# Moving ScalarE's keep copies and staged bank copies in the Up stage of a fused attention and two-MLP kernel

**Trace summary.** The page is one execution under the profiler, slowest core; times in us unless marked ns, Lnnn a source line. Parts: engine busy times, 40 slices in busy tenths (PEclk is TensorE's granted clock), DMA queues, the critical chain, the costliest instruction groups (busy, mean ns, idle before and its releaser), DMA issues.

```text
span 788.9 us, 15528 instructions
## 1 busy us (share of the span) xinstructions
PE 781.2 (99%) x6110; PEld 639.4 (81%) x6110; DVE 587.6 (74%) x934; ACT 471.2 (60%) x741; POOL 65.3 (8%) x156
## 2 busy tenths in 40 slices
PE   8999999999999999999999999999999999999998
PEld 5888888888887888888888888888878888888886
DVE  6988989987897897647663336656699698779775
ACT  4768887777864546456664456656744555445543
POOL 1223233322210000000000000000000000000000
PEclk9999999999999999999999999999999999999999
DMA  8845876775859498386755686545923730562002
GB/s 298 310 161 187 251 219 204 210 204 165 256 154 303 165 364 266 101 261 215 281 197 174 214 279 227 188 160 190 394 83 109 269 130 27 172 239 97 27 1 80
DMA packets 80663, 154.42 MB, mean 196 GB/s; under 512 B 6480, under 2 KB 31184, under 8 KB 80592
## 3 DMA queue, kind: packets, MB, share of 16 engines
q1 hardware_dynamic: 80592, 153.45, 58.3%
HBM read 96.80 MB, written 56.62 MB: 194 GB/s over the span
## 4 chain that ended last, share of the span: by engine, by line
PE 86%; DVE 5%; DMA 4%; ACT 2%; issue 2%; SPq 1%; POOL 1%; POOLq 0%; DVEq 0%; ACTq 0%
PE hid_a L823 22%; PE scores_ps L823 19%; PE hid_b L823 19%; PE attn_ps L823 12%; PE probs_ps L823 6%; PE attn_ps L816 3%; DMA g_scratch<-g_out 3%; PE scores_ps L788 3%; PE probs_ps L800 1%; DMA x_scratch<-x_stage 1%; DVE ring_lo L1346 1%; SPq L543 1%; ACT xw_raw L1068 1%; DVE g_blk L1561 0%; DVE lnT L1402 0%
## 5 line engine op out<-in xcount | busy, mean ns | idle before, releaser
L999 ACT ACTIVATE ring_hi<-g_blk 128x512 fp32r<-128x512 f32 x168 | 105.8, 632 | 107.8 <-PE hid_b L823 40.1
L1346 DVE TENSOR_TENSOR ring_lo<-g_blk,ring_hi 128x512 fp32r<-128x512 f32 x168 | 115.7, 689 | 38.0 <-ACT ring_hi L999 34.8
L1207 ACT ACTIVATE g_out<-g_out 128x512 f32<-128x512 f32 x72 | 45.4, 630 | 68.7 <-DVE g_out L1545 36.8
L823 PE MATMUL scores_ps<-x_op_P_hi,w_hi 128*128 128x512 f32 x144 | 56.1, 390 | 0.0
L823 PE MATMUL scores_ps<-x_op_P_lo,w_hi 128*128 128x512 f32 x144 | 56.0, 389 | 0.0
L823 PE MATMUL scores_ps<-x_op_P_hi,w_lo 128*128 128x512 f32 x144 | 56.0, 389 | 0.0
L823 PE MATMUL hid_b<-ring_hi,w_hi 128*128 128x512 f32 x128 | 50.0, 391 | 0.2 <-DVE ring_lo L1346 0.2
L823 PE MATMUL hid_b<-ring_lo,w_hi 128*128 128x512 f32 x128 | 49.8, 389 | 0.0
L823 PE MATMUL hid_b<-ring_hi,w_lo 128*128 128x512 f32 x128 | 49.8, 389 | 0.0
L999 ACT ACTIVATE wide_hi<-ln_blk 128x1024 fp32r<-128x1024 f32 x32 | 33.6, 1060 | 24.0 <-DVE ln_blk L1476 8.3
L1346 DVE TENSOR_TENSOR wide_lo<-ln_blk,wide_hi 128x1024 fp32r<-128x1024 f32 x32 | 38.8, 1220 | 8.3 <-ACT wide_hi L999 8.1
(11 more groups left out here) (230 smaller groups left out, 2075.8 us busy)
## 6 DMA issues: line engine op xcount, KB each, us to landing
g_scratch<-g_out SPq DMA_DIRECT2D x96, 256.0 KB, 2.8
g_blk<-g_scratch SPq DMA_DIRECT2D x48, 512.0 KB, 7.2
attn_buf<-qk_in SPq DMA_DIRECT2D x32, 440.0 KB, 5.9
attn_buf<-v_in SPq DMA_DIRECT2D x32, 384.0 KB, 3.8
ln_scratch<-lnT SPq DMA_DIRECT2D x24, 512.0 KB, 6.3
ln_blk<-ln_scratch SPq DMA_DIRECT2D x24, 512.0 KB, 6.7
w_raw<-w_in SPq DMA_DIRECT2D x16, 512.0 KB, 4.4
t_raw<-x_scratch SPq DMA_DIRECT2D x24, 256.0 KB, 4.1
```

What stands on the lines that cost most here:

```text
L823: mm = pe.matmul(psum, weights[i], data[j], start=first and n == 0, stop=last and n == 2, skip_group_check=goes_on)
L999: return act.activation(dst, src, ACT.Copy)
L1207: act.activation(x, x, ACT.Prelu, alpha=0.01).then_inc(s_g[q], 1)
L1346: return ve.tensor_tensor(dst, x, hi.bitcast(f32), ALU.subtract)
```

**Starting point.**

| what | before |
|---|---|
| median of 3 runs | 792.14 us (790.58 to 792.35) |
| the profiled execution | 790.68 us, span 788.9 us |
| TensorE matmul busy | 781.2 us (99%) |
| VectorE, ScalarE busy | 587.6 us (74%), 471.2 us (60%) |
| granted TensorE clock | 1.0 |
| staged copies `x_stage<-hid_a`, `<-hid_b`, start | 327.08, 328.05 |
| `keep1(0)` start, length | 329.01, 0.63 |
| `keep2(0)` start, length | 331.59, 0.63 |
| VectorE: low part of slice 2, start | 331.25, 2.02 long |
| VectorE: low part of `operand(0, 6)`, start | 334.48, 1.23 long |
| VectorE: `add22(0)`, start | 335.62, 0.69 long |
| ScalarE: `leak22(0)`, start | 336.34, 0.63 long, after VectorE's `add22` |
| copy of P1 in pair 1: start, length | 336.88, 0.58 |

**Task.**

```python
def reference(q, k, v, mem_k, mem_v, ...):          # seq 768, batch 4, 8 heads of 64
    attn = chunked_attention(q, k, v, mem_k, mem_v)  # chunks of 32, window 64
    x = attn.transpose(0, 2, 1, 3).reshape(3072, 512)
    # first MLP: 512 -> 1024 -> 512
    h = x @ w_in1
    solu = h * softmax(h)
    x = layernorm(solu) * g_ln @ w_out1
    # second MLP: 512 -> 2048 -> 512
    h = x @ w_in2                                    # "Up"
    g = np.maximum(0.01 * h, h)                      # the leaky step
    return g @ w_out2                                # "Down"
```

**Modification.** In pair 0 the last two of the four staged copies come after `keep1(0)`, and `w2_hi(2)` moves from behind `keep1(0)` to behind `keep2(0)`. In the first pair of spans 1 and 2 (pairs 8 and 16) `keep1` stands ahead of the `leak22` of the pair before. VectorE's, TensorE's and the DMA queue's lists are unchanged.

```diff
-                for m in range(KM):
+                for m in range(KM if n == 0 else KM // 2):
                     copy(x2_stage[n][:, m, :], x2_ps[n][m]).then_inc(s_x2_copy, 1)
+
+            def rest_of_stage_x2():
+                for m in range(KM // 2, KM):
+                    copy(x2_stage[1][:, m, :], x2_ps[1][m]).then_inc(s_x2_copy, 1)
...
-                if i >= 1:
+                if i >= 1 and j >= 1:
                     leak22(i - 1)
                 keep1(i)
+                if i >= 1 and j == 0:
+                    leak22(i - 1)
                 if border:
                     operand(b + 1, 0)
                 if i == 0:
-                    w2_hi(2)
-                elif 2 <= i < PAIRS2 - 1:
+                    rest_of_stage_x2()
+                if 2 <= i < PAIRS2 - 1:
                     w2_hi(i + 1)
...
                 keep2(i)
+                if i == 0:
+                    w2_hi(2)
```

**After the run.** The kernel needs nearly the same time, 0.23% more.

The changed kernel takes 792.92 us (median of 16 runs, 791.59 to 794.62), the kernel before 790.61 us (16 runs in the same comparison, 789.58 to 793.37). The ratio is 1.0023, with a 95% interval of 1.0015 to 1.0030: slower by about 1.8 us (0.0023 x 790.61). The two medians alone differ by 2.31 us, which is 1.0029 and still within the interval; the size of the slowdown is known from the times only as 1.2 to 2.4 us.

The account below looks back on a forecast made before the run. TensorE was taken to bound the kernel. P6 of pair 1 some 1.75 us late, holding the 0.2 us gain, plus 0.1 for drawn-out matmuls: 792.14 + 1.85 gives 794.0 us, range 792.0 to 795.2.

Parts of the forecast that it names:

- TensorE bounds the kernel, so its wait is lost: Where the change acts, a microsecond of TensorE held up is a microsecond of the end; nothing behind takes it back.
- The staged copies free 0.2 us: Pair 0: with two staged copies less ahead, the copy of P1 ends before P6 is due, gaining about 0.2 us.
- The swap at the borders gives nothing: At the border the copy of P1 had 1.3 us to spare before P6, so nothing is gained in either border.
- The shift and the slack: Third weight slice's high part 2.2 us later, 0.52 us slack before P6 of pair 1, which starts some 1.75 us late.
- the 0.52 us of slack: Time between the end of the copy of P1 of pair 1 (337.46) and the start of P6 (337.98) before.
- The drawn-out matmuls behind P6's wait: After the wait at P6 of pair 1, drawn-out first matmuls add 0.1 us.
- The way to no slowdown: Slice's conversion starts earlier or a chain link overlaps, slack takes most of the shift: 791.9 us; within 0.2% had chance 0.42.
- P4 of pair 0: It waits for the third keep copy and is held in passing, within the same sum; no size of its own given.

**Why the prediction was right.**

**The main cause.** The changed kernel is slower by about 1.8 us (ratio 1.0023, interval 1.0015 to 1.0030) because one conversion now comes too late. The change makes the high part of the third weight slice 2.2 us later (4.77 us after the start of Up, 2.60 before), and a chain hangs on it: the slice's low part on VectorE, the high part of the last operand on ScalarE, which waits for that low part, the operand's low part, the add into the 22 buffer, the leaky step on it, and the keep copy of P1 of pair 1. TensorE needs that copy for P6 of pair 1, and P6 came 1.66 us later than before (12.76 us after the start of Up, 11.10 before). With this move put back and all else of the change kept, the kernel took 790.94 us, ratio 1.0002 against before (0.9993 to 1.0012). With this move alone it took 793.87 us, ratio 1.0039 (1.0026 to 1.0052). With the move kept and the last operand taken out of the chain (its high part behind the third keep copy on ScalarE, its low part behind the add on VectorE) it took 790.57 us, ratio 1.0001 (0.9992 to 1.0010).

**TensorE bounds the kernel, so its wait is lost.** It held. TensorE was busy for 99% of the span before and after. P6 of pair 8 stood 1.96 us later in the trace after, 0.17 of which was there at the start of Up: 1.79 us. The last matmul stood 2.08 us later. What was lost in pair 1 wasn't regained in the 380 us behind it. In Down the chain that ended last leaves TensorE for some 20 us in the changed kernel and runs over ScalarE and VectorE; they read what Up made, so the loss passes through them too: VectorE's first add there starts at 573.28 after and at 571.16 before.

**The staged copies free 0.2 us.** The forecast was that P6 of pair 0 would no longer wait for the copy of P1. It held. Before, the first matmul of P6 of pair 0 started 0.31 us after the one ahead of it and the second 0.34 us after that; after the change, each step is 0.23. In the kernel whose last operand was taken out of the chain, P6 of pair 1 started 10.88 us after the start of Up, 0.22 earlier than before. In the changed kernel this gain is swallowed as forecast, since the later wait is for ScalarE and not for TensorE's own work.

**The swap at the borders gives nothing.** It held. The copy of P1 of pair 8 had 1.3 us to spare. With the swap at the borders alone the kernel took 791.10 us, ratio 1.0004 (0.9994 to 1.0014), and P6 of pair 8 stood 66.69 us behind P6 of pair 1, 66.71 before.

**The shift and the slack.** The conversion was forecast 2.2 us later, from 329.48 to about 331.7, and measured 2.17 us later, counted from the start of Up. The forecast didn't say how the second keep copy gets from 331.59 to 331.2 with P6 only 0.2 us earlier. Before, that copy stood behind the slice's conversion and the leaky step behind it (331.07, 0.66 us long), while P6 was done near 331.35 (its last matmul at 330.96, 0.39 long); with the slice out of its way it started 0.43 us earlier, counted from the start of Up, which is the 331.2 forecast. At the other end of the chain the copy of P1 of pair 1 started 2.13 us later; less the 0.52 us of slack and with the 0.05 us that now lie between the copy's end and P6, this is the 1.66 us measured at P6's start. The forecast said some 1.75 there, but its own figures give 1.68 (339.66 less 337.98): 0.07 us of its sum has no source. The drawn-out matmuls behind P6's wait, forecast at 0.1, measured 0.13 and brought the 1.79 us at pair 8, 0.06 under the forecast sum. That sum, 1.85 us, is 0.23% of 792.14, and the ratio measured is 1.0023. Its interval also holds ratios under 1.002, to which the forecast gave a chance of 0.42. The absolute time, 792.92 us against 794.0 forecast, is lower because the kernel before took 790.61 us in the longer comparison and not 792.14.

**The way to no slowdown.** The forecast named it: the conversion starts earlier than placed, or a link of the chain overlaps and the slack takes most of the shift. It didn't happen: of the 2.17 us by which the conversion came later, 2.13 arrived at the end of the chain.

**P4 of pair 0.** It was forecast to be held in passing, within the same sum. It started 0.71 us after its turn (337.28, not 336.57), and P6 1.04 us after the end of P4's six steps; the two and P4's drawn-out start, 0.13, make 1.88 us over the undisturbed 10.88 (48 steps of 0.227 us from the start of Up), which is the same 12.76. An earlier wait on a chain that ends in a later one is not added to it.

The Trainium skill (Trainium Architecture — The Big Picture, Inside one NeuronCore) says that each engine has its own instruction stream and that engines meet only through semaphores. This trace agrees, and shows the price: the third keep copy, 0.58 us long, had its input ready by about 334.05 (the last matmul of P7 started at 333.62 and takes 0.39), yet stood in ScalarE's list behind an operand that waited for VectorE, and ran at 336.65.

**What stays open.** The move of the slice alone cost more than expected before it was run, 1.0039 against 1.0025; its interval (1.0026 to 1.0052) overlaps that of the whole change. Its trace has 2.01 us of it by pair 8 and 1.25 us more behind, beside a store at the start of Down that took 12.81 us, where it took 11.60 before, and two more waits of 0.2 us. The same path from pair 8 to the last matmul took 379.86 to 380.98 us in the traces of the kernels that weren't slower, so a part of it may be variation; what made the store longer is open.

**What to carry to other kernels.**

Before a conversion is moved later on an in-order engine, follow what waits for it on the other engines and back: count from its start to the next matmul that needs the end of that chain, and take off the slack there. Here that gave 2.2 - 0.5 us, for a change meant to win 0.2. When a keep copy that frees a bank stands behind an operand that is first used three products (4.08 us) later, swap the two, and on VectorE the operand's low part with the add in the same way: here that took the whole cost away with the conversion left late. And ask first how much the wait that a reordering removes is worth; at the borders it was nothing, with 1.3 us to spare.

**What the runs showed of the hardware.**

In Up a wait costs TensorE more than its own length: the first matmul after each one is recorded as 0.50 us and not 0.39, and the second starts 0.34 us after it, not 0.227. From the first of the six matmuls after a wait to the next product it is 1.49 us (339.81 to 341.30 after the change), and 1.36 otherwise. The same 0.50 us and step of 0.33 to 0.34 us stand at P6 of pair 0 before, whose wait was only 0.08 us (0.31 less 0.227), at P7 of pair 0 with the slice put back, and at both waits of the changed kernel: 0.11 to 0.13 us lost beyond the wait.

Back to back, these matmuls of 512 columns start 0.227 us apart at full granted clock (2.4 GHz). The Trainium skill (TensorE: Matmul & The Clock Gate, Wait — 56ns, not 53.3ns?) gives 215.7 ns for 512 columns; the trace's own step is 5% longer, and the count of 48 steps to 10.88 us confirms it.

ScalarE's copies overlap: one of 0.60 us that is followed by ready work lets the next start 0.49 us after it (331.33 and 331.82 after the change).
